# Attention output computed transposed, and GpSimd's indexed DMAs written out one by one, in a chain of chunked attention and two expert layers

## The chip, the cores and the metric

The kernel runs on one core of one Trainium2 chip. The metric is the device time of one execution in microseconds. The engines work side by side, each on its own queue: TensorE (PE, with its weight loads shown apart as PEld), VectorE (DVE), ScalarE (ACT), GpSimd (POOL) and SyncE (SP), which here only starts DMAs. They meet through semaphores.

## What is computed

Three layers run one after the other, each on the output of the last:

```
# attention, per batch (4) and head (8), 768 time steps, width 48
S_re, S_im = a_t * (S_re, S_im) (complex), S_re += k_t v_t^T
y_t = q_t . S_re
x = y as (4*768) rows of 8*48 = 384
# expert layer 1: logits = x @ w_gate + bias[modality]; one expert of 8 per row
out[row] = gate * (relu(x[row] @ w1[e]) @ w2[e])          # w1 384x1024, w2 1024x384
# expert layer 2: noisy logits, the two best experts per row, weighted and added
```

All of it is in f32. The expert layers' large products are split into high and low parts (three products of type fp32r for one f32 product).

## The kernel before

**Attention** (`attention_phase`) cuts time into 8 chunks of 96 steps. It goes through the batches two at a time (`NU` = 2 passes, `UB` = 2 batches a pass), so a pass has 16 chunk steps. Ahead of each pass the decays are normalised and multiplied up along the chunk (`scan`, on VectorE and GpSimd), and scaled q and k are transposed by TensorE into `QT` and `KT` (line 619). The decays of the second pass are normalised and scanned during the chunk steps of the first, on VectorE, ScalarE and GpSimd: steps 1 to 8 take one slice of the normalisation each, steps 9 to 15 take seven links of the scan each.

One chunk step n, on TensorE, in the order of its queue before the change:

- `scores(n + 1)`, line 634: for each of 8 heads K^T against Q^T, a 96x96 product, into the two banks `SC`. VectorE multiplies it by the causal mask into `P` (line 552).
- `logits` of step n - 2, line 677: three products of 96 rows of x against 8 gate columns, after ScalarE has copied the transposed rows into `xT` (line 439).
- `outputs_and_states(n)`: for each head two products added in PSUM, P against V (line 648) and Q^T against the state Z (line 650). The stationary operand is 96 rows by 96 columns, the moving one 96 by 48; the result `Y` has time in its partitions. Then for each head K against V into `W` (line 660), which VectorE adds to Z (`sum_state`, line 562).
- `rows_transposed(n - 1)`, line 670: three transposes of `xrow`.

An f32 product is two passes of the array in the trace (an x16 group is 8 products); a transpose is one. The state goes from `sum_state` over a swap of its halves by two DMAs (`swap_state`, lines 223 and 224) and two VectorE operations (lines 570 and 576) to Z, used two steps later. `KN`, the scaled k of a step, has one buffer: `load_k` (line 231) comes on SyncE's queue behind the swap and waits until TensorE has finished the last `W`. `V` and `xrow` have two buffers. ScalarE copies Y to `xrow` (line 454); SyncE stores it to memory.

**Expert layers** (`expert_phase`). After the routing (VectorE, and TensorE at line 1001) the rows lie in tiles of 128 of one expert each: 31 tiles in layer 1, 55 in layer 2. For each tile GpSimd gathers x by the tile's row numbers, TensorE transposes it (line 1011), multiplies by w1 (line 1024), transposes h (line 1049), multiplies by w2 (line 1040), VectorE scales the result into `y` and GpSimd scatters it. In layer 2 the rows that are already in the output are gathered first into `part` and added (line 1408), so that gather has to wait for the scatter of the tile before. GpSimd works in a loop with a register as the tile number, so it first copies a column of the index table `idx` to `ixg` or `ixs` (lines 928, 939), lets a wait settle, and starts the DMA with the copy. In layer 1 it also gathers the noise rows of layer 2 into `nz` and copies them to `NZ`.

Of the kernel before, what the change touches and what calls it, by code (L numbers as in the profile page):

```python
# [16 lines left out]
N = B * S  # L17
# [17 lines left out]
def attention_phase(nc, q, k, v, a_re, a_im, w_gate, x_dram, k_dram, L, WL, s_exp, experts):  # L35
# [17 lines left out]
    HG = H // 2  # L53
    STEPS = NC * UB
    BANKS = 4

    with ExitStack() as ctx:
# [6 lines left out]
        def sem(name):  # L64
# [16 lines left out]
        GT = sb("GT", [W2, 4, 128])  # L81
# [5 lines left out]
        xT = room_sq[:, 0:DM * C // 128].rearrange("p (k c) -> p k c", c=C)  # L87
        Zt, Zd = [room_sq[0:W2, DM * C // 128 + i * DM:DM * C // 128 + (i + 1) * DM].rearrange("p (h d) -> p h d", d=D)
                  for i in range(2)]
# [7 lines left out]
        wg = sb("wg", [128, 3, NE])  # L97
# [36 lines left out]
        s_yf = sem("s_yf")  # L134
        s_x = sem("s_x")
# [54 lines left out]
        def _(sp):  # L190
            sp.dma_start(wg[:], w_gate.rearrange("(k p) e -> p k e", p=128)).then_inc(s_wg, 16)

            def store(u, n):
                g, (c, bl) = u * STEPS + n, chunk_of(n)
                sp.wait_ge(s_yf, g + 1)
                sp.dma_start(x_v[(u * UB + bl) * NC + c], xrow[:, g % 2]).then_inc(s_xo[g % 2], 16)
# [38 lines left out]
            load_v(0, 0)  # L235
            for u in range(NU):
# [7 lines left out]
                for n in range(STEPS):  # L244
# [4 lines left out]
                    if n:  # L249
                        store(u, n - 1)  # L250
# [15 lines left out]
                store(u, STEPS - 1)  # L266
# [51 lines left out]
        def _(g):  # L318
            g.memset(ident[:], 0.0).then_inc(s_init, 1)
# [64 lines left out]
        def _(act):  # L384
# [24 lines left out]
            for u in range(NU):  # L409
# [26 lines left out]
                def rows_of_x(n):  # L436
                    nonlocal ring
                    act.wait_ge(s_t, ring + 1)
                    act.activation(xT.rearrange("p a b -> p (a b)"), T[ring % BANKS][:, 0:3 * C], ACT.Copy).then_inc(s_tf, 1)
                    ring += 1  # L440
# [7 lines left out]

                for n in range(STEPS):
                    g = u * STEPS + n  # L450
                    act.wait_ge(s_y, g + 1)
                    if g >= 2:
                        act.wait_ge(s_xo[g % 2], 16 * (g // 2))
                    act.activation(xrow[:, g % 2], Y[0:C, 0:DM], ACT.Copy).then_inc(s_yf, 1)
                    if n >= 2:
                        gate_rows(n - 2)
                    if n:
                        rows_of_x(n - 1)
                    if u + 1 < NU:
                        for i in norms_at(n):  # L460
                            squares(u + 1, i)
                            root(u + 1, i)
                gate_rows(STEPS - 2)
# [4 lines left out]
        def _(dve):  # L468
# [30 lines left out]
            for u in range(NU):  # L499
# [42 lines left out]
                if u:  # L542
                    dve.wait_ge(s_x, STEPS * u)
                dve.memset(Z[:], 0.0).then_inc(s_z0, 1)
# [49 lines left out]
        def _(pe):  # L594
# [11 lines left out]
            for u in range(NU):  # L606
# [31 lines left out]
                def outputs_and_states(n):  # L638
# [6 lines left out]
                    for h in range(H):  # L645
                        if h % HG == 0:
                            pe.wait_ge(s_p, 2 * g + 1 + h // HG)
                        pe.matmul(Y[0:C, h * D:(h + 1) * D], P[:, h // HG, h % HG, :], V[:, g % 2, h, :],  # L648
                                  start=True, stop=False)
                        last = pe.matmul(Y[0:C, h * D:(h + 1) * D], QT[:, column(n, h), :], Z[:, bl, h, :],  # L650
                                         start=False, stop=True)
                    last.then_inc(s_y, 1)
                    if n >= STATE_STEPS:
                        pe.nop().then_inc(s_x, 1)
                        return
# [8 lines left out]
                def rows_transposed(n):  # L664
# [4 lines left out]
                    for i in range(3):  # L669
                        last = pe.transpose(t[:, i * C:(i + 1) * C], xrow[:, g % 2, i * 128:(i + 1) * 128], ident[0:C, 0:C])  # L670
                    last.then_inc(s_t, 1)

                def logits(at):
                    t = bank()
                    pe.wait_ge(s_tf, at)
                    for i in range(3):
                        last = pe.matmul(t[0:C, 0:NE], xT[:, i, :], wg[:, i, :], start=(i == 0), stop=(i == 2))
                    last.then_inc(s_t, 1)

                rows = {}  # L680
                if u == 0:
                    pe.wait_ge(s_wg, 16)
# [3 lines left out]
                for n in range(STEPS):  # L686
                    if n + 1 < STEPS:
                        scores(n + 1)
                    if n >= 2:
                        logits(rows[n - 2])  # L690
                    outputs_and_states(n)
                    if n:
                        rows_transposed(n - 1)
                        rows[n - 1] = ring
                logits(rows[STEPS - 2])
                rows_transposed(STEPS - 1)
                logits(ring)
# [27 lines left out]
def expert_phase(nc, layer, P, cols, L, x_in, WL, WLr, WH, s_w, experts, x_out, modality=None, bias=None,  # L725
# [14 lines left out]
    with ExitStack() as ctx:  # L740
# [65 lines left out]
        ixg = sb("ixg", [128, 1], U32)  # L806
        ixs = sb("ixs", [128, 1], U32)
# [23 lines left out]
        s_settle = sem("s_settle")  # L831
        s_i0 = sem("s_i0")
        s_xg = sem("s_xg")
        s_ixg = sem("s_ixg")
        s_ixs = sem("s_ixs")
# [9 lines left out]
        if first:  # L845
# [4 lines left out]
            nz = sb("nz", [128, NE])  # L850
# [3 lines left out]
            s_ty, s_yt, s_lg, s_le, s_nz, s_nc = [sem(n) for n in ("s_ty", "s_yt", "s_lg", "s_le", "s_nz", "s_nc")]  # L854
# [39 lines left out]
        def _(g):  # L894
# [12 lines left out]
            if first:  # L907
# [3 lines left out]
                g.memset(nz[:], 0.0).then_inc(s_i0, 1)  # L911
# [11 lines left out]
            def settle():  # L923

                g.sem_inc(s_settle, 1)

            def gather(t):
                g.tensor_copy(ixg[:], idx[:, bass.ds(t, 1)]).then_inc(s_ixg, 1)  # L928
                g.wait_ge(s_ixg, t + 1)
                settle()  # L930
                g.indirect_dma_start(out=xg[:], out_offset=None, in_=x_in,  # L931
                                     in_offset=bass.IndirectOffsetOnAxis(ap=ixg[:], axis=0),
                                     bounds_check=N - 1, oob_is_err=False).then_inc(s_xg, 16)

            def scatter_part(t, later):

                if later:
                    g.wait_ge(s_sc, 16 * t)
                g.tensor_copy(ixs[:], idx[:, bass.ds(t, 1)]).then_inc(s_ixs, 1)  # L939
                if first:  # L940
                    if later:
                        g.wait_ge(s_nz, 16 * t)
                        g.tensor_copy(NZ[:, bass.ds(t - 1, 1), :], nz[:].unsqueeze(1)).then_inc(s_nc, 1)
                        g.wait_ge(s_nc, t)
                    g.wait_ge(s_ixs, t + 1)
                    settle()
                    g.indirect_dma_start(out=nz[:], out_offset=None, in_=noise,
                                         in_offset=bass.IndirectOffsetOnAxis(ap=ixs[:], axis=0),
                                         bounds_check=N - 1, oob_is_err=False).then_inc(s_nz, 16)
                else:  # L950
                    if later:
                        g.wait_ge(s_y, t)
                    g.wait_ge(s_ixs, t + 1)
                    settle()
                    g.indirect_dma_start(out=part[:], out_offset=None, in_=x_out,
                                         in_offset=bass.IndirectOffsetOnAxis(ap=ixs[:], axis=0),
                                         bounds_check=N - 1, oob_is_err=False).then_inc(s_pg, 16)

            def scatter(t):
                g.wait_ge(s_ixs, t + 1)  # L960
                g.wait_ge(s_y, t + 1)
                settle()
                g.indirect_dma_start(out=x_out, out_offset=bass.IndirectOffsetOnAxis(ap=ixs[:], axis=0),
                                     in_=y, in_offset=None,
                                     bounds_check=N - 1, oob_is_err=False).then_inc(s_sc, 16)

            def tile(t, later, ahead):
                scatter_part(t, later)
                if ahead:
                    g.wait_ge(s_tx, t + 3)  # L970
                    gather(t + 3)
                scatter(t)
# [519 lines left out]
```

## Time and profile before

| | us |
|---|---|
| median of 3 runs | 1685.45 (1682.73 to 1686.42) |
| the profiled execution, its own time | 1680.12 |
| its span, first to last instruction | 1678.3 |
| mean granted TensorE clock, as a share of 2.4 GHz | 0.848 |
| TensorE busy | 1327.6 (79%) |
| VectorE busy | 794.2 (47%) |
| GpSimd busy | 614.8 (37%) |
| ScalarE busy | 429.6 (26%) |

The stages, in us from the start of the span: preparation of the first pass to 181, its 16 chunk steps to 366, the rest of the scan and the preparation of the second pass to 434, its chunk steps to 614, layer 1 to 1034 (its tiles from 664), layer 2 to 1678 (its tiles from 1101). A TensorE record runs from start to a modelled end and overlaps the next one, so the cost of a pass is read from the distance of two starts, not from a record's length.

### The profile page before, as it was taken

Reading aid. Unit: us, or ns where it says so; the run is one execution under the profiler, and the core shown is the slowest. Engines: PE = TensorE matmul, PEld = TensorE weight load, DVE = VectorE, ACT = ScalarE, POOL = GpSimd, SP = SyncE. Lnnn points to the kernel's source line nnn. Section 1 sums busy time; section 2 is a strip of 40 time slices with the busy share of each in tenths; the row PEclk is TensorE's granted clock in tenths of the full one; section 3 lists DMA queues with packets and bytes.
Section 4 is the critical chain, followed back from the end, with each engine's and each line's share of the span. In section 5 each row is a group of like instructions: output and inputs, shape, how many; then the busy total and the mean of one; then the engine's idle time right before and its main releaser. Section 6 shows DMA issues by size and latency. Waiting matters only on the chain. (4 is left out here: it accounts for less than half of the span.)

```text
span 1678.3 us, 27803 instructions
## 1 busy us (share of the span) xinstructions
PE 1327.6 (79%) x7697; PEld 1214.5 (72%) x7698; DVE 794.2 (47%) x1325; ACT 429.6 (26%) x819; POOL 614.8 (37%) x1011
## 2 busy tenths in 40 slices
PE   0005789975799965799999983579999999999997
PEld 0004689963799954689999973468788787888996
DVE  7989477989422236442222242972424424242221
ACT  3007312017200022222233322322222222222221
POOL 2768312778300000343333321043434434343332
PEclk9999855558855555899999987789999999999999
DMA  6002463212372230211111022412232331311110
GB/s 229 0 0 85 131 222 71 56 38 78 126 238 68 70 108 26 90 38 38 31 38 38 25 78 79 150 35 92 94 134 59 118 126 50 126 50 60 53 47 6
DMA packets 105782, 134.40 MB, mean 80 GB/s; under 512 B 60630, under 2 KB 82861, under 8 KB 105216
## 3 DMA queue, kind: packets, MB, share of 16 engines
q1 hardware_dynamic: 90208, 95.83, 18.1%
q0 software_dynamic: 15520, 37.89, 7.2%
q8 instruction: 29, 0.48, 0.1%
q14 instruction: 25, 0.20, 0.0%
HBM read 100.66 MB, written 35.78 MB: 81 GB/s over the span
## 5 line engine op out<-in xcount | busy, mean ns | idle before, releaser
L1040 PE MATMUL G<-WH,hH 128*128 x688 | 240.2, 349 | 25.3 <-issue 15.3
L1024 PE MATMUL G<-WH,xH 128*128 x516 | 217.1, 421 | 27.1 <-DVE xL L1388 9.8
L1040 PE MATMUL G<-WH,hL 128*128 x688 | 232.7, 338 | 0.0
L1040 PE MATMUL G<-WLr,hH 128*128 x688 | 232.7, 338 | 0.0
L1024 PE MATMUL G<-WLr,xH 128*128 x516 | 208.3, 404 | 0.0
L1024 PE MATMUL G<-WH,xL 128*128 x516 | 207.9, 403 | 0.0
L1129 ACT ACTIVATE hH<-TH 128x512 fp32r<-128x512 f32 x172 | 93.5, 596 | 375.4 <-PE TH L1049 375.4
L1134 ACT ACTIVATE room<-G 128x512 f32<-128x512 f32 x172 | 102.8, 598 | 294.6 <-PE G L1024 294.6
L1388 DVE TENSOR_TENSOR xL<-TX,xH 128x384 fp32r<-128x384 f32 x86 | 47.9, 557 | 253.9 <-ACT xH L1124 252.3
L1040 PEld LDWEIGHTS G<-WH,hH 128*128 128x128 f32 x688 | 129.3, 188 | 31.2 <-issue 31.1
L1024 PEld LDWEIGHTS G<-WH,xH 128*128 128x128 f32 x516 | 100.1, 194 | 50.7 <-issue 30.0
L1408 DVE SCALAR_TENSOR_TENSOR room<-G,smap,part 128x384 f32<-128x384 f32 x55 | 34.0, 618 | 213.4 <-DMA part<-out_dram,ixs 114.9
L648 PE MATMUL Y<-V,P 96*96 96x48 f32 x512 | 127.4, 347 | 2.9 <-DMA V<-in_v_dram 2.3
L1040 PEld LDWEIGHTS G<-WLr,hH 128*128 128x128 f32 x688 | 129.5, 188 | 0.0
L1040 PEld LDWEIGHTS G<-WH,hL 128*128 128x128 f32 x688 | 129.2, 188 | 0.0
L650 PE MATMUL Y<-Z,QT 96*96 96x48 f32 x512 | 127.2, 346 | 0.0
L1395 DVE TENSOR_TENSOR hL<-TH,hH 128x512 fp32r<-128x512 f32 x172 | 110.7, 685 | 31.8 <-ACT hH L1129 31.5
L931 POOL DMA_INDIRECT xg<-x,ixg x86 | 91.6, 1065 | 74.5 <-POOL ixg L928 73.2
L1024 PEld LDWEIGHTS G<-WH,xL 128*128 128x128 f32 x516 | 99.8, 193 | 24.5
L1024 PEld LDWEIGHTS G<-WLr,xH 128*128 128x128 f32 x516 | 100.4, 195 | 20.4
L344 POOL TENSOR_TENSOR sq<-X,Gd 96x384 f32<-96x384 f32 x28 | 23.6, 841 | 248.4 <-DVE X L562 248.4
L648 PEld LDWEIGHTS Y<-V,P 96*96 96x96 f32 x512 | 106.5, 266 | 3.1 <-DMA V<-in_v_dram 2.4
(235 smaller groups left out, 2418.2 us busy)
## 6 DMA issues: line engine op xcount, KB each, us to landing
WL<-in_moe_w_dram SPq DMA_DIRECT2D x26, 1536.0 KB, 6.8
k_scaled<-stage SPq DMA_DIRECT2D x32, 288.0 KB, 2.1
KN<-k_scaled SPq DMA_DIRECT2D x28, 288.0 KB, 3.7
WL<-in_a_re_dram SPq DMA_DIRECT2D x16, 288.0 KB, 5.2
WL<-in_a_im_dram SPq DMA_DIRECT2D x16, 288.0 KB, 5.8
WL<-in_q_dram SPq DMA_DIRECT2D x2, 2304.0 KB, 11.2
WL<-in_k_dram SPq DMA_DIRECT2D x2, 2304.0 KB, 13.6
V<-in_v_dram SPq DMA_DIRECT2D x32, 144.0 KB, 3.7
```

The lines of the kernel that those rows point to most:

```text
L344: g.tensor_tensor(Zd, X[:], Gd[:, bl * H:(bl + 1) * H, c:c + 1].to_broadcast([W2, H, D]), ALU.mult).then_inc(s_zd, 1)
L648: pe.matmul(Y[0:C, h * D:(h + 1) * D], P[:, h // HG, h % HG, :], V[:, g % 2, h, :], start=True, stop=False)
L650: last = pe.matmul(Y[0:C, h * D:(h + 1) * D], QT[:, column(n, h), :], Z[:, bl, h, :], start=False, stop=True)
L931: g.indirect_dma_start(out=xg[:], out_offset=None, in_=x_in, in_offset=bass.IndirectOffsetOnAxis(ap=ixg[:], axis=0), bounds_check=N - 1, o ...
L1024: m = pe.matmul(G1[j][:], x[:, k * 128:(k + 1) * 128], w[:, bass.ds(slot, 1), at], start=(n == 0), stop=(n == 3 * KD - 1))
L1040: m = pe.matmul(G2[:, 0:DM], x[:, k * 128:(k + 1) * 128], w[:, bass.ds(slot, 1), at], start=(n == 0), stop=(n == 3 * KF - 1))
L1129: act.activation(hH[:, j * 512:(j + 1) * 512], TH[j][:], ACT.Copy).then_inc(s_hh, 1)
L1134: act.activation(h[:, j * 512:(j + 1) * 512], G1[j][:], ACT.Relu).then_inc(s_h, 1)
L1388: dve.tensor_tensor(xL[:], TX[:, 0:DM], xH[:].bitcast(F32), ALU.subtract).then_inc(s_xt, 1)
L1395: dve.tensor_tensor(hL[:, at], TH[j][:], hH[:, at].bitcast(F32), ALU.subtract).then_inc(s_ht, 1)
L1408: dve.scalar_tensor_tensor(out=y, in0=G2[:, 0:DM], scalar=w, in1=part[:], op0=ALU.mult, op1=ALU.add).then_inc(s_y, 1)
```

## The change

**Attention.** The two products of an output change operands: V (96x48) and Z (96x48) are now stationary, P and Q^T (96x96) move. The result has the head's 48 columns in its partitions and time along the bank; even heads go to PSUM partitions 0 to 47, odd heads to 64 to 111, by which the built instruction addresses one half of the array's columns for each. ScalarE copies Y in two parts (48 partitions each) into one of two buffers `YT`, laid over `sq` and `GT` and cleared by VectorE once a pass (two more memsets of 128x384). From YT TensorE makes the rows of x (four transposes instead of three) and the logits (four products instead of three), now next to each other; ScalarE copies the rows to `xrow`, and SyncE stores them one step later than before. The gate weights are loaded in two parts into cleared room.

TensorE's queue in the first pass, around the end of one step's outputs. Before:

```order
L650 MATMUL Y<-Z,QT 96x48
L660 MATMUL W<-V,KN 96x48 x8
L670 MATMUL T<-ident,xrow 128x96 x3
L634 MATMUL S<-QT,KT 96x96 x8
L677 MATMUL T<-wg,sq 96x8 x3
L648 MATMUL Y<-V,P 96x48
```

After (`GT` or `sq` is YT):

```order
L673 MATMUL Y<-QT,Z 48x96
L683 MATMUL W<-V,KN 96x48 x8
L693 MATMUL T<-ident,GT 96x112 x4
L700 MATMUL T<-wg,GT 96x8 x4
L656 MATMUL S<-QT,KT 96x96 x8
L672 MATMUL Y<-P,V 48x96
```

The logits moved ahead of the scores, so that the scores stand directly before the outputs.

ScalarE's queue in the same place, one step of the first pass with its slice of the normalisation. Before:

```order
L454 ACTIVATE xrow<-Y 96x384
L446 ACTIVATE L<-T 96x8
L439 ACTIVATE sq<-T 128x288
L396 ACTIVATE stage<-WL 128x576
L397 ACTIVATE stage<-WL 128x576
L402 ACTIVATE stage<-stage 128x576
```

After:

```order
L474 ACTIVATE sq<-Y 48x384 x2
L456 ACTIVATE xrow<-T 96x384
L465 ACTIVATE L<-T 96x8
L410 ACTIVATE stage<-WL 128x576
L411 ACTIVATE stage<-WL 128x576
L416 ACTIVATE stage<-stage 128x576
```

One copy became two, and the slice of the normalisation now stands behind the copy of the logits, which follow the transposes on TensorE.

**Expert layers.** GpSimd's loop is written out. Each indexed DMA reads its column of `idx` in place, so the copies and the settling waits are gone; the noise is gathered straight to `NZ`. GpSimd's queue in the loop of layer 2, one tile, before:

```order
L939 COPY ixs<-idx 128x1
L953 REGISTER_ALU
L955 DMA part<-out_dram,ixs 128x384
L970 REGISTER_ALU
L928 ISA
L928 COPY ixg<-idx 128x1
L929 REGISTER_ALU
L931 DMA xg<-x,ixg 128x384
L963 DMA out_dram<-room,ixs 3072x384
```

After, two tiles:

```order
L954 DMA part<-out_dram,idx 128x384
L943 DMA xg<-x,idx 128x384
L959 DMA out_dram<-room,idx 3072x384
L954 DMA part<-out_dram,idx 128x384
L943 DMA xg<-x,idx 128x384
L959 DMA out_dram<-room,idx 3072x384
```

The order of the three DMAs of a tile is the same, and so are the waits for `y`, for the scatter before and for the transposes of x.

The core of the diff:

```
-                    act.activation(xrow[:, g % 2], Y[0:C, 0:DM], ACT.Copy).then_inc(s_yf, 1)
-                    if n >= 2:
-                        gate_rows(n - 2)
+                    for o in range(2):
+                        at = slice(ODD * o, ODD * o + D)
+                        last = act.activation(YT[g % 2][at], Y[at, 0:HP * C].rearrange("p (h c) -> p h c", c=C), ACT.Copy)
+                    last.then_inc(s_yf, 1)
                     if n:
                         rows_of_x(n - 1)
+                        gate_rows(n - 1)
...
+                dve.wait_ge(s_sc, NST * (u + 1))
+                for buf in YT:
+                    dve.memset(buf, 0.0)
                 dve.memset(Z[:], 0.0).then_inc(s_z0, 1)
...
-                        pe.matmul(Y[0:C, h * D:(h + 1) * D], P[:, h // HG, h % HG, :], V[:, g % 2, h, :],
-                                  start=True, stop=False)
-                        last = pe.matmul(Y[0:C, h * D:(h + 1) * D], QT[:, column(n, h), :], Z[:, bl, h, :],
-                                         start=False, stop=True)
+                        p, o = divmod(h, 2)
+                        to = Y[ODD * o:ODD * o + D, p * C:(p + 1) * C]
+                        pe.matmul(to, V[:, g % 2, h, :], P[:, h // HG, h % HG, :], start=True, stop=False)
+                        last = pe.matmul(to, Z[:, bl, h, :], QT[:, column(n, h), :], start=False, stop=True)
...
-                    for i in range(3):
-                        last = pe.transpose(t[:, i * C:(i + 1) * C], xrow[:, g % 2, i * 128:(i + 1) * 128], ident[0:C, 0:C])
+                    for p in range(HP):
+                        last = pe.transpose(t[0:C, p * 128:p * 128 + YR], YT[g % 2][0:YR, p, :], ident[0:YR, 0:YR])
...
-                    pe.wait_ge(s_tf, at)
-                    for i in range(3):
-                        last = pe.matmul(t[0:C, 0:NE], xT[:, i, :], wg[:, i, :], start=(i == 0), stop=(i == 2))
+                    for p in range(HP):
+                        last = pe.matmul(t[0:C, 0:NE], YT[g % 2][0:YR, p, :], wg[0:YR, p, :],
+                                         start=(p == 0), stop=(p == HP - 1))
...
             def gather(t):
-                g.tensor_copy(ixg[:], idx[:, bass.ds(t, 1)]).then_inc(s_ixg, 1)
-                g.wait_ge(s_ixg, t + 1)
-                settle()
...
+            for t in range(NT):
                 if first:
+                    noise_rows(t)
                 else:
+                    rows_so_far(t)
+                if t + 3 < NT:
                     gather(t + 3)
                 scatter(t)
```

## Rows read from the trace of the kernel before

**Rows 1.** The page: busy tenths and granted clock in 40 slices of the span.

```profile
PE   0005789975799965799999983579999999999997
PEclk9999855558855555899999987789999999999999
```

**Rows 2.** Windows by stage: PE, PEld, DVE, ACT, POOL busy (x), PEclk, DMA share, GB/s.

```profile
181.00:366.00 185.00, 173.06 (x1133) 169.62 (x1133) 137.23 (x283) 29.92 (x71) 73.01 (x190) 0.54 0.40 111
...
434.00:614.00 180.00, 173.91 (x1135) 172.90 (x1135) 39.98 (x75) 15.39 (x48) 11.76 (x14) 0.53 0.41 113
...
1101.00:1678.00 577.00, 541.28 (x2912) 481.89 (x2912) 199.55 (x245) 146.80 (x274) 227.71 (x272) 0.99 0.23 76
```

**Rows 3.** Timeline of TensorE, one step of the second pass: start, us, operation, count.

```profile
500.27 0.70 PE L670 MATMUL T<-ident,xrow 96*128 96x96 f32 x3
500.77 2.77 PE L634 MATMUL S<-QT,KT 96*96 96x96 f32 x16
503.33 1.02 PE L677 MATMUL T<-wg,sq 128*96 128x8 f32 x6
504.20 0.53 PE L648 MATMUL Y<-V,P 96*96 96x48 f32 x2
...
509.33 2.76 PE L660 MATMUL W<-V,KN 96*96 96x48 f32 x16
```

**Rows 4.** Timeline of TensorE, the first steps of the first pass.

```profile
188.27 1.56 PE L634 MATMUL S<-QT,KT 96*96 96x96 f32 x16
189.67 0.29 PE L648 MATMUL Y<-V,P 96*96 96x48 f32 x2
...
194.29 1.56 PE L660 MATMUL W<-V,KN 96*96 96x48 f32 x16 [1.78 <-DMA KN<-k_scaled]
195.68 0.43 PE L670 MATMUL T<-ident,xrow 96*128 96x96 f32 x3
```

**Rows 5.** Timeline of SyncE's DMA queue in the same steps.

```profile
189.05 0.64 SPq L223 DMA_DIRECT2D XS<-X  x1
...
190.35 0.58 SPq L231 DMA_DIRECT2D KN<-k_scaled  x1
```

**Rows 6.** Windows around the granted clock (columns as in rows 2).

```profile
435.10:438.40 3.30, 3.30 (x23) 3.30 (x22) 1.11 (x2) 0.00 (x0) 0.00 (x0) 0.50 0.63 139
438.50:448.60 10.10, 8.66 (x103) 8.54 (x101) 3.61 (x7) 0.97 (x2) 0.84 (x1) 1.00 0.30 67
449.00:600.00 151.00, 148.69 (x935) 148.60 (x934) 33.82 (x63) 11.94 (x37) 10.92 (x13) 0.50 0.44 125
643.00:655.00 12.00, 12.00 (x58) 12.00 (x58) 9.15 (x25) 0.00 (x0) 0.00 (x0) 0.50 0.00 0
...
1066.50:1069.80 3.30, 3.30 (x17) 3.30 (x17) 3.12 (x4) 1.91 (x1) 0.00 (x0) 0.50 0.49 131
1070.00:1073.00 3.00, 3.00 (x30) 3.00 (x28) 2.60 (x9) 0.66 (x1) 0.00 (x0) 1.00 1.05 382
300.00:354.00 54.00, 54.00 (x342) 54.00 (x340) 50.03 (x153) 3.85 (x12) 44.34 (x137) 0.50 0.28 64
```

**Rows 7.** Timeline of TensorE, transposes of the preparation.

```profile
176.44 1.51 PE L619 MATMUL T<-ident,stage 128*96 128x128 f32 x12 [2.08 <-POOL stage L313]
```

**Rows 8.** Timeline of VectorE, one step of the first pass.

```profile
242.83 0.46 DVE L477 TENSOR_SCALAR stage<-stage 128x576 f32<-128x576 f32 x1 [3.02 <-ACT stage L402]
...
250.30 1.01 DVE L552 TENSOR_TENSOR P<-S,mask 96x384 f32<-96x384 f32 x2
```

**Rows 9.** Timeline of GpSimd, one tile of layer 2.

```profile
1284.40 0.18 POOL L939 COPY ixs<-idx 128x1 uint32 x1 [1.71 <-DMA out_dram<-room,ixs]
1285.47 1.05 POOL L955 DMA_INDIRECT part<-out_dram,ixs  x1 [0.89 <-POOL ixs L939]
```

**Rows 10.** Waits of VectorE in the tiles of layer 2: us in total, times, longest.

```profile
DVE room L1408 <- DMA part<-out_dram,ixs: 114.9, 26, 7.8
```

**Rows 11.** Groups by line: busy us, mean ns.

```profile
L544 DVE MEMSET Z<- 96x768 f32 x2 | 1.4, 698 | 0.2
```

## What the change was expected to do

> **What bounds the kernel now.** I read the busy tenths and the clock first, then windows by stage, then the timelines of single chunk steps, then the waits of the expert tiles. In [rows 1] TensorE is busy at 9 tenths almost everywhere from the fifth slice on, but in two stretches, slices 6 to 9 and 12 to 16, which are the chunk steps, the granted clock is 0.5: the lower of the two levels, 1.2 GHz. [rows 2] say the same by stage: each run of 16 chunk steps takes 180 to 185 us with TensorE busy 173 to 174 of them at a mean clock of 0.53 or 0.54, while the tiles of layer 2 run at 0.99. In the second pass nothing else works much (VectorE 40 of 180 us), so TensorE's passes at 1.2 GHz are its time. [rows 3] give them: scores 16 passes from 500.77 to 503.33, 0.160 each; logits 6 in 0.87; outputs 32 from 504.20 to 509.33, 0.160 each; W 16 passes of 0.160, 2.56; transposes 3 in 0.50. Sum 11.62 us. [rows 4] give the same at 2.4 GHz: scores (189.67 - 188.27) / 16 = 0.087, W the same.
>
> The cost of a pass does not depend on what moves as long as the stationary side is wide: 8 columns cost 0.145, 48 cost 0.160 and 96 cost 0.160, all behind a weight load of 96 columns. Where more moves than is loaded, the moving side counts: the transposes of [rows 7] load 96 columns, move 128, and 12 starts span 1.51 - 0.30 (about one record), 0.110 each at 2.4 GHz against 0.087. So for half the columns loaded and 96 moved I expect the price of 96 moved.
>
> **Why the clock may move.** In [rows 6] the scores alone, 96 columns moving behind 96 loaded, run dense from 435.1 to 438.4 at 0.50, and right behind them the clock is 1.00. The routing products with 110 columns moving behind 128 loaded run dense from 1066.5 to 1069.8 at 0.50, and at 1070 the clock is 1.00. But the routing products of layer 1, 62 columns behind 128, are dense for 12 us at 0.50 (643 to 655) and nothing rises, and in 151 us of chunk steps (449 to 600), records busy 98%, nothing rises either. In those steps scores alternate with outputs and W that move 48 columns behind 96 loaded, and with the logits. After the change the outputs move 96 columns as the scores do, and by the new order the scores stand directly before them: each step then has 2.56 + 5.13 = 7.7 us of passes like those ahead of the rise at 438. The other side: the clock falls where TensorE pauses. At 445 to 449 outputs of the old kind are followed by a wait of 1.5 us and W; the rise of 438 ends there.
>
> The Trainium skill, "TensorE: Matmul & The Clock Gate", Part 1, says that sustained activity of TensorE releases the clock and an idle stretch takes it back, and its advice is to keep the engine busy without gaps. Taken by the busy records, that speaks against any gain here: the engine is busy 98% before and would be after, so the level would not change; the trace disagrees with that reading, since 98% busy went with 0.50 for 151 us. What it would give is the first rival below.
>
> **Parts of the sum, second pass.** At 2.4 GHz TensorE's step is scores 1.40, outputs 32 x 0.087 = 2.78, W 1.39, logits now 8 passes at about 0.08 = 0.64, transposes 4 with 112 columns at 0.096 to 0.105 = 0.4: 6.6 us. But the chain of KN is longer: the last W ends near 188.35, the swap is issued at 189.05, KN at 190.35 behind it on the same queue, and the next W starts at 194.29 [rows 4, 5]. That is 5.95, and with the W itself 1.39, 7.35 us a step. KN is late next, with 0.7 us of pause each step, and the clock fell behind a pause at 449. At 1.2 GHz the step is 2.56 + 5.13 + 2.56 + 8 x 0.145 + 4 x 0.187 = 12.15. I take a fifth of the steps' time at the low level: 0.8 x 7.35 + 0.2 x 12.15 = 8.3 us. The window of 935 passes at 73 a step holds 12.8 steps of 11.8 us [rows 6]; ten of them are undisturbed by the expert weights' loads: 10 x (11.62 - 8.3) = 33 us saved. The steps before (a fall at 449, then three loads of 3 MB that share the DMA engines with V, KN and the swap) I give 1 us each, 4, and the last, which has no W, 2. Sum -39.
>
> **Outputs on half the array.** No row shows a product addressed to half of the columns. From below: two heads' passes run beside each other, 2.56 us instead of 5.13 at 1.2 GHz. From above: the load of 48 columns (half of 0.160) is not hidden and adds to a pass, 0.240, 7.7 us. I take no difference, as the nearest row, the scores with 96 moving, costs what the outputs cost now. At 2.4 GHz even half would be hidden behind KN.
>
> The skill's "TensorEngine Tiling", Key Properties, says that different tiles load and multiply in parallel, but that a change of the tiling mode drains TensorE. Heads alternate between two places with four passes each, so 7 of 32 passes could hide: 1.1 us a step at 1.2 GHz; the two drains a step speak against. No row here shows either; the bounds above contain it.
>
> **First pass.** Steps 1 to 8 also carry the normalisation. [rows 8]: the mask at 250.30 is 12.0 us after the one before; VectorE waits 3.02 us for ScalarE's root, whose squares wait for the copies behind TensorE's transposes. The loop goes over two steps: half a mask 0.5, scores 2.56, logits 0.9, outputs 5.13, W 2.56, transposes 0.6, then copies, squares, root and normalisation with the turn, about 11.8. At 2.4 GHz with KN late and the logits now ahead of the squares: 0.5 + 1.4 + 2.8 + 1.7 (KN) + 1.4 + 1.1 + 11.8 = 20.7, 10.3 us a step; at 1.2 GHz TensorE's own 12.15 rules. The pauses are longer here, so I take half and half, 11.2: 8 x 0.8 = 6 us saved. Steps 9 to 15: VectorE is busy 50.0 of 54 us in [rows 6], the rest are hand-overs of the scan to GpSimd; a faster TensorE brings nothing. So the first pass is bound by VectorE, and -6 stands beside -39.
>
> **Added.** Two memsets of 384 columns per pass, half of Z's 0.70 each [rows 11], stand on VectorE ahead of the first mask: 4 x 0.35 = +1.4. The last store of x now comes after transposes and copy, +1.5 at the end of the attention. ScalarE gets one copy more a step (0.5), with over 8 us idle in a step of the second pass: nothing. The cleared gate room and its loads lie far ahead of their use: nothing.
>
> **GpSimd.** [rows 9]: between the landing of a scatter and the start of the next gather lie the copy, 0.18, and 0.89 more. The static instruction list still has a register move before each indexed DMA, so I expect most of the 0.89 to be the DMA's own start-up; gone are copy and settling, 0.3 a tile. From below: nothing on the path; from above: all of 1.07. VectorE waited for `part` in 26 tiles [rows 10]; TensorE itself pauses 577 - 541 = 36 us in layer 2 [rows 2], mostly behind the expert changes, where scatter and gather chase each other for a few tiles. About 10 tiles at 0.3: -3 (0 to -28 with 26 x 1.07). Layer 1 waits for none of it; its GpSimd work is hidden behind TensorE.
>
> **Sum**: -39 - 6 + 1.4 + 1.5 - 3 = -45 on the profiled 1680.1, so 1635. The median of the runs lies 5.3 above that execution, so 1640.
>
> **Rivals.**
>
> 1. *The clock stays at 1.2 GHz.* For it: a pause each step; the low level lasted through 151 us; no row shows what the clock does behind products with 48 columns loaded. Against: the two rises in [rows 6]. Then a step is 12.15 instead of 11.62 in 14 steps of the second pass, +7.4, in the first +0.15 in 8 steps, +1, the added 2.9, GpSimd -3: +8, 1693. This is the slower side; it decides if outputs cost 0.160 a pass or more. If heads overlap by 7 passes, 28 x -1.1 turns it into about -15 in the second pass and nothing in the first: 1677.
> 2. *The clock stays at 2.4 GHz throughout and little waits.* Second pass 7.35 in 10 steps, -43, with -10 around them, first pass 8 x 1.7 = -14, GpSimd -8: -72 after additions, 1613. Against it: the fall at 449 after 1.5 us of pause, and the KN wait that comes with each fast step.
> 3. *Half-array outputs are dear*, 0.240 a pass at 1.2 and 0.13 at 2.4 GHz: a fast step is 6.6 + 1.4 = 8.0, beyond KN; with the low level a third of the time, (2 x 8.0 + 14.7) / 3 = 10.2: -14 in ten steps, -12 in all: 1673. If the clock stays low too, it is 14 x 3.1 = +43, 1728.
>
> **Chances.** Forecast 0.56 (own range 1622 to 1658), rival 2 0.14, rival 1 0.10 dear side and 0.08 with overlap, rival 3 0.09 and 0.03 with the low clock. 1606 to 1690 leaves about 0.05 below and 0.1 above. 0.2% of the time, 3.4 us, is what a measurement of this kernel can tell from no change. Faster: 0.56 + 0.14 + 0.07 + 0.07 = 0.84; slower 0.11; within 0.05.
>
> **What would show it.** The clock rows of slices 12 to 16: eights or nines would confirm, fives are rival 1. The start distances of the passes of an output: 0.160 or 0.087 as taken, less if heads overlap, more if loads show. TensorE's wait before W named KN. Steps of 10 to 11 us in the first pass, with VectorE above 9 tenths. In layer 2, the distance from a scatter's landing to the next gather: 0.8 as taken, near zero if the wait was the copy's. The forecast is wrong if the clock falls at the pause before W in every step, or if the outputs, not KN, bound the fast step.

## The result, and the profile after

| | before | after |
|---|---|---|
| median, us | 1685.2 (1682.73 to 1686.42, 4 runs) | 1641.81 (1638.6 to 1645.86, 4 runs) |
| the profiled execution | 1680.12 | 1638.6 |
| its span | 1678.3 | 1636.7 |
| mean granted clock | 0.848 | 0.85 |

The ratio is 0.9746, with an interval of 0.9721 to 0.977. The time was forecast at 1640. It came out there by another way, and by luck, as two errors of nearly equal size cancelled: the step that carried most of the sum, the rise of TensorE's clock, did not take place. The page of the kernel after, busy tenths and granted clock in 40 slices, which answers to [rows 1]:

```profile
PE   0005678874589955899999974469999999999997
PEclk9999855557855555899999997679999999999999
```

Both stretches of chunk steps still stand at fives. Windows by stage of the kernel after (columns as in [rows 2]):

```profile
181.00:366.00 185.00, 152.25 (x1184) 143.97 (x1184) 137.10 (x281) 40.64 (x88) 72.63 (x187) 0.53 0.39 111
435.00:595.00 160.00, 149.06 (x1184) 142.34 (x1184) 40.24 (x75) 26.23 (x65) 11.77 (x14) 0.54 0.47 127
450.00:590.00 140.00, 133.75 (x1020) 128.03 (x1021) 34.82 (x65) 21.86 (x54) 10.93 (x13) 0.50 0.50 136
...
1080.00:1628.00 548.00, 535.62 (x2912) 481.82 (x2912) 198.83 (x245) 146.24 (x274) 201.55 (x163) 0.99 0.25 80
```

The second pass of chunk steps fits into 160 us instead of 180, at the same low clock. The products of layer 2 run from 1080.8 to 1628.2, 547.4 us; before they ran from 1101.7 to 1669.8, 568.1. By the first and last start of each stage in the two traces, the 41.6 us of span divide into 21.1 in the second pass, 20.7 in the products of layer 2 and 1.5 in those of layer 1; against them the second pass begins 1.4 us later than before, and the hand-overs between the stages take 0.4 more together.

Where the second pass got shorter is seen in one step. Timeline of TensorE after (start, us, operation, count), to be held against [rows 3]:

```profile
499.62 2.85 PE L656 MATMUL S<-QT,KT 96*96 96x96 f32 x16
502.40 0.57 PE L672 MATMUL Y<-P,V 96*48 96x96 f32 x4
502.75 0.54 PE L673 MATMUL Y<-QT,Z 96*48 96x96 f32 x4
503.07 0.56 PE L672 MATMUL Y<-P,V 96*48 96x96 f32 x4
...
505.17 2.80 PE L683 MATMUL W<-V,KN 96*96 96x48 f32 x16
507.76 0.95 PE L693 MATMUL T<-ident,GT 112*96 112x112 f32 x4
508.50 1.34 PE L700 MATMUL T<-wg,GT 112*96 112x8 f32 x8
509.69 1.57 PE L656 MATMUL S<-QT,KT 96*96 96x96 f32 x8
```

The step is 509.69 - 499.62 = 10.1 us. Its 32 passes of outputs start between 502.40 and 504.87 and take 2.56 us, not 5.13. The groups tell why: four passes in 0.57 us, where four in a row at 0.160 with a record of 0.37 would give 0.85. Pass by pass, an even head's and an odd head's start 13 to 35 ns apart and the next two 0.160 us after them. The two halves of the array work fully beside each other, although the two passes of such a pair stand four places apart in the queue. Of the 2.57 us saved, about 0.4 are lost in two gaps (ahead of the outputs and ahead of W) and 0.56 in the longer transposes (0.74 instead of 0.50) and logits (1.19 instead of 0.87). That leaves the 1.5 us by which the step fell from 11.6.

### The profile page after: what moved, and what is told of

The parts are those of the page before. It is cut to its first block and busy times, and to the rows that moved or that the text cites. A ratio compares the mean times of both kernels' runs of the same rounds, so it can differ in the third digit from the quotient of the medians.

```text
span 1636.7 us, 26944 instructions
## 1 busy us (share of the span) xinstructions
PE 1274.7 (78%) x7793; PEld 1156.0 (71%) x7794; DVE 796.1 (49%) x1329; ACT 450.7 (28%) x851; POOL 573.5 (35%) x809
## 5 line engine op out<-in xcount | busy, mean ns | idle before, releaser
L1027 PE MATMUL G<-WH,hH 128*128 x688 | 239.8, 349 | 10.1 <-DVE hL L1382 10.1
L943 POOL DMA_INDIRECT xg<-x,idx x86 | 107.7, 1253 | 225.8 <-PE TX L998 110.4
L954 POOL DMA_INDIRECT part<-out_dram,idx x55 | 78.2, 1422 | 141.7 <-DMA out_dram<-room,idx 131.5
L959 POOL DMA_INDIRECT out_dram<-room,idx x55 | 56.5, 1028 | 180.9 <-DVE room L1395 175.9
```

What stands on the lines that cost most here:

```text
L943: g.indirect_dma_start(out=xg[:], out_offset=None, in_=x_in, in_offset=at_rows(t), bounds_check=N - 1, oob_is_err=False).then_inc(s_xg, 16)
L959: g.indirect_dma_start(out=x_out, out_offset=at_rows(t), in_=y, in_offset=None, bounds_check=N - 1, oob_is_err=False).then_inc(s_sc, 16)
L1027: m = pe.matmul(G2[:, 0:DM], x[:, k * 128:(k + 1) * 128], w[:, bass.ds(slot, 1), at], start=(n == 0), stop=(n == 3 * KF - 1))
```

## The experiments

The chips of the experiments ran the kernel before in 1677 to 1679 us, so ratios are compared, not microseconds. The kernel after was timed on the first chip only.

**Each half of the change alone.** First the new attention with the old expert layers, then the reverse.

```
attention_phase of after  +  expert_phase of before       # attention_only
attention_phase of before +  expert_phase of after        # gpsimd_only
```

> The attention of the changed kernel with the expert layers of the kernel before. Theory (the outputs and the transposed rows give about half, GpSimd's part the other half): the second pass's step stays at 10.1 us and the attention ends at about 594.6 us; layer 2 stays at 568.1 us; 1660 to 1667 us, that is 19 to 25 under the kernel before. Rival (the recorded sum, GpSimd 3 of 43): within 5 us of the changed kernel, 1637 to 1647.

Measured: 1660.73 against 1677.95 us, ratio 0.989 (0.9871 to 0.9908), 17 us less.

> The attention of the kernel before with the expert layers of the changed kernel. Theory: the attention ends at about 614.4 us as before, layer 2's products take 547.4 instead of 568.1 us, layer 1's 356.6 instead of 358.1; 1660 to 1667 us. Rival (the recorded -3): 1680 to 1684. If the two parts help or hinder one another, the two gains don't add up to the 43.4 us of the whole change.

Measured: 1660.35 against 1677.95, ratio 0.9901 (0.9884 to 0.9918), 18 us less. Windows of TensorE (us, busy, clock, DMA share, GB/s), the first of the new attention alone, the second of the new GpSimd code alone:

```profile
450.00:590.00 140.00, 133.58 (x1006) 0.50 0.49 135
```

```profile
1100.00:1647.00 547.00, 535.23 (x2911) 0.99 0.25 80
```

In the first the steps are 10.1 us at 0.50 and layer 2 takes as long as before; in the second layer 2 is done in 547 us and the attention ends at 616.5. Each part brings its gain without the other, and they are about equal. The two ratios multiply to 0.979, the whole change gave 0.9746 (0.9721 to 0.977) on its own chip: some 8 us more (4 to 12 by the interval). Three of them are seen in the two traces, and they are the clock's: in the kernel after, TensorE ran at 0.94 from 434 to 440 us and at 1.00 from 440 to 447, with the new attention alone at 0.68 and 0.50. Its first seven steps took 66.8 us instead of 63.8, the pass 161.8 instead of 158.8; the steps behind them are alike. The kernel with wider moves for W (below), whose later steps are those of the kernel after, stood at 0.9792 on its chip, so nothing but the one measurement on the first chip says that the parts give more together than alone. What made the rest there stays open.

**The copies back, the loop still written out.**

```
+ g.tensor_copy(ixs[:], idx[:, t:t + 1]).then_inc(s_ixs, 1)
+ g.wait_ge(s_ixs, t + 1)
+ g.sem_inc(s_settle, 1)
- g.indirect_dma_start(out=part[:], ..., in_offset=at_rows(t), ...)
+ g.indirect_dma_start(out=part[:], ..., in_offset=at_rows(ixs), ...)    # xg, the noise and the scatter likewise
```

> The changed kernel with GpSimd still written out tile by tile, but with the copies of a tile's indices put back ahead of its gathers and scatter (the copy for the part and the scatter at its old place, before the wait for the products' end). Theory: it is the copies that are held while VectorE works, so nearly all of the 20.7 us in layer 2 comes back: the copy at a change of expert takes about 1.6 us again and the gather behind it 3.4; 1655 to 1663 us. Rival: it is the loop's own register work and branches, and the copies cost only their 0.2 us each: 1640 to 1648 us.

Measured: 1659.2 us, ratio 0.9888 (0.9871 to 0.9904). The products of layer 2 take 1649.2 - 1081.4 = 567.8 us, against 568.1 before: the whole gain comes from taking out the copies with their waits, and the loop itself cost nothing. The delay reaches TensorE, which bounds the stage. These are its waits ahead of the products with w2 (us in total, times, longest; `issue` means that the profile names nothing that ended them), first before, then with the copies put back; in the kernel after there are none of this kind:

```profile
PE G L1040 <- issue: 15.3, 16, 1.5
```

```profile
PE G L1043 <- issue: 14.9, 16, 1.6
```

What a copy does is seen where an expert changes. Timelines of the kernel before, GpSimd first, then VectorE:

```profile
1196.90 1.61 POOL L939 COPY ixs<-idx 128x1 uint32 x1 [1.72 <-DMA out_dram<-room,ixs]
1199.41 3.39 POOL L955 DMA_INDIRECT part<-out_dram,ixs  x1 [0.89 <-POOL ixs L939]
...
1196.71 1.76 DVE L1378 CAST WH<-WL  x1 [2.25 <-issue]
1198.51 3.36 DVE L1380 TENSOR_TENSOR WLr<-WL,WH  x1
```

And the same place after:

```profile
1174.67 1.77 POOL L954 DMA_INDIRECT part<-out_dram,idx  x1 [2.42 <-DMA out_dram<-room,idx]
1176.75 3.06 POOL L943 DMA_INDIRECT xg<-x,idx  x1 [0.31 <-issue]
...
1173.77 1.76 DVE L1365 CAST WH<-WL  x1 [2.19 <-issue]
1175.57 3.36 DVE L1367 TENSOR_TENSOR WLr<-WL,WH  x1
```

Before, a copy of 128 numbers met VectorE's cast of a slice of the weights and took 1.61 us instead of 0.18 ([rows 9]); it ended with the cast. So the gather of `part` started 0.9 us into the subtraction behind it and took 3.39 instead of 1.05. After, the gather starts 0.9 us ahead of the subtraction and ends 0.87 us into it, and only the gather of x, which is needed three tiles later, is held. The copies put back show the old picture; here the copy ends with the first of two subtractions in a row:

```profile
1103.96 1.64 POOL L946 COPY ixs<-idx 128x1 uint32<-128x1 uint32 x1 [1.61 <-DMA out_dram<-room,ixs]
1106.51 3.25 POOL L970 DMA_INDIRECT part<-out_dram,ixs  x1 [0.91 <-POOL ixs L946]
...
1102.21 6.62 DVE L1186 TENSOR_TENSOR WLr<-WL,WH 128x3072 fp32r<-128x3072 f32 x2
```

From scatter to scatter, six tiles of layer 2 take 12.2 to 12.4 us in the kernel before and with the copies put back, and 9.5 to 9.9 after: 16.6 of the 20.8 us by which the 54 distances became shorter. The other tiles give the rest. The Trainium skill, "SBUF — State Buffer", section "SBUF: two separate sides", says that GpSimd and some of VectorE's operations share a pair of ports, which the one that starts first holds for its whole instruction while the other is blocked. The copy that ends with the cast agrees.

**All heads on one half of the array.** This kernel leaves out half of the attention's result: the even heads' results are overwritten by the odd ones'.

```
- to = Y[ODD * o:ODD * o + D, p * C:(p + 1) * C]
+ to = Y[0:D, p * C:(p + 1) * C]
- ... act.activation(YT[g % 2][at], Y[at, 0:HP * C]...
+ ... act.activation(YT[g % 2][at], Y[0:D, 0:HP * C]...
```

> The changed kernel with the odd heads' products addressed to the same partitions 0 to 47 as the even ones', so that all 32 passes of a step's outputs use one half of the array's columns (the odd heads' results take the place of the even ones' and both copies read them; that part of the output is another). Theory: the halves were the gain, so 32 passes take 5.1 instead of 2.56 us and the second pass's step 12.6 instead of 10.1, +31 us in 12 to 13 steps: 1668 to 1676 us. Rival 1: the order of the operands was the gain and the halves are none: 1638 to 1646 us. Rival 2: the chip counts the passes' moving columns, and 7.7 us of passes with 96 columns in a row lift the clock to 2.4 GHz as forecast: steps near 8.3 us, 1618 to 1640 us.

Measured: 1633.43 us in 2 runs, ratio 0.9735 (0.9716 to 0.9754). By the ratio it can't be told from the kernel after on the first chip; its trace ends the attention 8.4 us earlier (586.2 against 594.6). The time lies in the second rival's range. Windows over all engines (busy PE, PEld, DVE, ACT, POOL, then the clock), and two timeline rows of scores:

```profile
538.00:550.00 12.00, 11.53 (x131) 10.94 (x130) 3.70 (x8) 2.29 (x6) 1.68 (x2) 1.00 0.41 94
550.00:562.00 12.00, 10.62 (x68) 10.45 (x69) 2.85 (x6) 1.62 (x4) 0.84 (x1) 0.58 0.41 92
...
565.31 1.58 PE L656 MATMUL S<-QT,KT 96*96 96x96 f32 x16
...
572.33 2.76 PE L656 MATMUL S<-QT,KT 96*96 96x96 f32 x16
```

The forecast's mechanism shows here: with the outputs unbroken on one half for 5.1 us, TensorE reaches 2.4 GHz and falls back in turns. The last nine distances from mask to mask on VectorE are 7.5, 11.5, 11.8, 6.7, 7.0, 7.3, 12.9, 6.7 and 10.2, 9.1 in the mean, where the forecast had 8.3. Between 450 and 590 us the mean clock is 0.78; after the change it is 0.50. With operands of 96 partitions the two gains exclude each other: the halves beside each other save 2.5 us a step at the low level, and with them the clock does not rise.

**Evens first, then odds.**

```
+ pe.wait_ge(s_p, 2 * g + 2)      # one wait for both halves of P, instead of one each
- for h in range(H):
+ for h in [*range(0, H, 2), *range(1, H, 2)]:
```

> The changed kernel with the heads' products issued evens first, then odds: the same 32 passes on the same halves, but 16 of one half and then 16 of the other. Theory: the halves run beside each other only as far as the queue lets an odd head's pass start while an even one's is under way; with 16 passes of one half ahead, there is no partner, so the outputs take about 5.1 us instead of 2.56, and the clock rises in part as it did with all on one half; ratio 0.966 to 0.976. Rival: the passes of the other half are taken out of order however far behind they stand: 2.56 us, clock at 1.2 GHz, ratio 0.972 to 0.978.

Measured: 1654.41 us in 2 runs (1648.47 and 1660.35), ratio 0.9863 (0.982 to 0.9907). The passes did what the theory said. TensorE's timeline:

```profile
539.46 0.56 PE L671 MATMUL Y<-P,V 96*48 96x96 f32 x2
...
541.41 0.56 PE L671 MATMUL Y<-P,V 96*48 96x96 f32 x4
541.73 0.56 PE L672 MATMUL Y<-QT,Z 96*48 96x96 f32 x4
542.09 0.53 PE L671 MATMUL Y<-P,V 96*48 96x96 f32 x2
...
544.14 2.80 PE L682 MATMUL W<-V,KN 96*96 96x48 f32 x16
```

The first odd pass starts only beside the thirteenth of 16 even ones, four places ahead of its turn; four pairs overlap and 24 passes stand alone. The ratio missed the 0.966 to 0.976: steps of 12.0 us at 1.2 GHz, and the clock rose in a few of them only (0.60 in the mean from 450 to 590 us), although the outputs took 4.7 us here and stood directly behind the scores.

**Wider moves for W.**

```
- pe.matmul(W[0:W2, h * D:(h + 1) * D], KN[:, h, :], V[:, g % 2, h, :], ...)
+ pe.matmul(W[0:W2, h * D:two * D], KN[:, h, :], V[:, g % 2, h:two, :]..., ...)    # two = min(h + 2, H)
```

> The changed kernel, but each of W's products takes the values of two heads (96 columns moved instead of 48); the next product writes over the surplus 48, so W is the same. A pass of W takes 0.160 us with its 96-column load as before, so at 1.2 GHz nothing gets longer. Theory A (the clock rises when enough columns are moved in a stretch; with the halves beside each other a step's 64 passes last too short a time for it, and W's half-width moves are what is missing): stretches of the second pass reach 2.4 GHz, with steps of 6 to 7.5 us among those of 10.1; the attention ends 15 to 35 us earlier, ratio to the kernel before 0.953 to 0.966. Theory B (it is the long unbroken row of passes of one half that lifts the clock, not the columns moved): no change, ratio 0.972 to 0.978, clock 1.2 GHz all along 450 to 590 us.

Measured: 1642.47 us, ratio 0.9792 (0.9776 to 0.9808). Theory A fell: steps of 10.1 us at 0.50, nothing rose from 450 us on. The ratio is just above theory B's range.

**The first pass's wait for the root.** ScalarE's squares and root go ahead of the two copies, and GpSimd's sum of the squares ahead of its product for the state.

```
+ squares(u + 1, i); root(u + 1, i)        # moved up, ScalarE
  rows_of_x(n - 1); gate_rows(n - 1)
- squares(u + 1, i); root(u + 1, i)
```

> The changed kernel with ScalarE's squares and root for the next unit issued ahead of the two copies for the chunk before, and GpSimd's sum of the squares ahead of its product for the state. In the first pass VectorE waits 3 us a step for the root. Theory: eight steps of the first pass go from 12.0 us to what TensorE needs at 1.2 GHz, 10.1, so 12 to 16 us less: ratio 0.965 to 0.969. Rival: the state's chain through GpSimd's product is what sets the step, and a product 1.4 us later gives it back: ratio 0.973 to 0.980.

Measured: 1627.85 us, ratio 0.9708 (0.9692 to 0.9724). Waits of VectorE from 205 to 300 us (total, times, longest), first after, then with early norms:

```profile
DVE stage L496 <- ACT stage L416: 31.3, 8, 10.2
```

```profile
DVE stage L497 <- ACT stage L417: 16.5, 7, 10.5
```

Besides the first wait of some 10 us, which is not touched, 3.0 us a step went to 1.0, and the steps from 12.0 to 10.1, TensorE's own pace at 1.2 GHz; the attention ends 13.8 us earlier by the trace. ScalarE's and GpSimd's queues were changed together, so which of the two held the step is not shown. On the same chip it is 14.6 us faster than the kernel with wider moves, whose later steps are those of the kernel after. The ratio stands a little above the range named.

**Both.** 

> Both edits of the two kernels with wider moves for W and with early norms. Theory: the first pass goes to VectorE's own 9 us a step in the stretches at 2.4 GHz; the gains add or more: ratio 0.935 to 0.955. If W's columns don't lift the clock, the ratio is that of the early norms alone.

Measured: 1629.65 us, ratio 0.9708 (0.9691 to 0.9725): early norms alone.

**Rows of zeros.** The operands of scores, outputs and W are extended to 128 partitions.

```
- QT = sb("QT", [W2, 128, C])
+ QT_all = sb("QT", [128, 128, C]); QT = QT_all[0:W2]      # KT, V, P, KN and Z likewise, rows 96 to 127 cleared once
- pe.matmul(SC..., KT[:, col, :], QT[:, col, :], ...)
+ pe.matmul(SC..., KT_all[:, col, :], QT_all[:, col, :], ...)
```

> The changed kernel with the operands of the scores, the outputs and W extended from 96 to 128 partitions by rows of zeros (cleared once in the first 60 us, in which TensorE has no work; the results are the same, the number of passes and columns too). Theory A (what lifts the clock is how much of the array works without a gap, rows included: all heads on one half lifted it by an unbroken 5.1 us of outputs, 96-column moves for W with a gap of 0.2 us ahead of each row of passes did not): the second pass runs mostly at 2.4 GHz, a step of 7 to 8 us instead of 10.1 and then waits for the load of keys (KN); the attention ends 20 to 40 us earlier; ratio to the kernel before 0.950 to 0.966. Theory B (rows of zeros count for nothing, or only the length of an unbroken row of passes counts): clock at 1.2 GHz from 450 to 590 us, ratio 0.972 to 0.980.

Measured: 1613.8 us, ratio 0.9617 (0.9601 to 0.9633). The page's clock and the window of the second pass:

```profile
PEclk9999667767968866999999986689999999999999
...
450.00:571.00 121.00, 97.18 (x1054) 0.77 0.57 158
```

The clock rises in both passes, and the ratio lies in theory A's range. From mask to mask the last nine steps take 7.8, 7.4, 6.3, 9.9, 5.9, 8.2, 7.2, 10.1 and 5.9 us, 7.6 in the mean. The first pass stays at 12.0 us a step at a clock of 0.7, as VectorE waits for the root there.

**Full rows with early norms.**

> The same with the early norms of the first pass (squares and root on ScalarE ahead of the copies for the chunk before, GpSimd's sum of the squares ahead of its product for the state). Early norms alone took the first pass to TensorE's own pace at 1.2 GHz (10 to 11 us a step). Theory A: with the clock up the first pass goes on to VectorE's 9 to 9.5 us a step in part; ratio 0.935 to 0.955. Theory B: ratio 0.966 to 0.973 as with early norms alone.

Measured: 1599.59 us, ratio 0.9534 (0.951 to 0.9558), in theory A's range. The first pass did not go on to 9 or 9.5 us a step, though: six of its steps took 10.1 as before. From 222 to 270 us VectorE is busy 47.3 of 48 us and TensorE 32.9 at a clock of 0.84, where with early norms alone TensorE was busy 47.0 and VectorE 41.0 at 0.50. So 10.1 us is nearly the same bound of two engines, and VectorE's is the one left. The waits of TensorE from 435 to 500 us, which led to the last experiment:

```profile
PE Y L681 <- DMA V<-in_v_dram: 13.3, 3, 5.2
PE W L692 <- DMA KN<-k_scaled: 4.0, 1, 4.0
```

**Full rows on the kernel before.**

> The kernel before the change with the operands of its scores, outputs and W extended to 128 partitions by rows of zeros, as in the changed kernel with full rows. It tells whether the clock needs the changed order of the outputs (96 columns moved a pass instead of 48). Theory A (the outputs of before move 48 columns behind a load of 96, so they work too little whatever the rows): the clock stays at 1.2 GHz in most of the second pass, steps of 11.6 us, ratio 0.985 to 1.002. Theory B (the rows alone do it): clock up in much of the second pass, 15 to 35 us saved, ratio 0.979 to 0.991 - and then the changed order has no part in it.

Measured: 1643.95 us, ratio 0.9799 (0.9771 to 0.9826), at the fast end of theory B's range. TensorE's window:

```profile
450.00:570.00 120.00, 111.64 (x932) 0.72 0.55 157
```

So the clock did not need the changed order of the outputs: the old one, 48 columns moved behind 96 loaded, had 0.72 with 128 partitions. The changed order with GpSimd's part is another 1.9% below it, of which GpSimd's part alone had given 1.0.

**The loads of expert weights spread over eleven steps**, on top of full rows and early norms.

```
- elif u + 1 == NU and 1 <= n <= RW:                        # two loads at each of steps 1, 2, 3
+ elif u + 1 == NU and n % 2 and n <= 4 * RW - 1:           # one load at each of steps 1, 3, ..., 11
```

> The changed kernel with full rows and early norms, and the six loads of the expert weights in the second pass issued at steps 1, 3, 5, 7, 9 and 11 instead of two each at steps 1, 2 and 3. In the run with full rows and early norms three steps (455, 468 and 481 us) waited 5.5, 5.3 and 3.4 us for the chunk's values, whose load stood behind 1.5 MB of weights. Theory: these steps fall from 12.4 to 13.9 us to 8 or 9; 10 to 15 us less, ratio 0.943 to 0.950. Rival: the swap of the state's halves and the load of keys wait for the weights in the later steps instead and take it back: ratio 0.950 to 0.956.

Measured: 1585.11 us (1580.69 to 1590.93), ratio 0.946 (0.9434 to 0.9485), in the theory's range and the fastest version here: 5.4% below the kernel before, about 2.9% below the one after by the ratios. The page's clock, the window of the second pass (all engines) and TensorE's waits in it:

```profile
PEclk9999968767779858999999995699999999999999
...
423.00:537.00 114.00, 96.17 (x1184) 90.92 (x1182) 38.89 (x74) 25.17 (x62) 11.75 (x14) 0.90 0.63 176
...
PE W L692 <- DMA KN<-k_scaled: 11.4, 8, 2.0
PE Y L681 <- DMA V<-in_v_dram: 3.3, 4, 1.2
```

The pass takes 114 us instead of 180 in the kernel before. The wait ahead of W for the keys, which the forecast had put next in line, is now the one that is left.

## Why the forecast held, and where it did not

- **The rise of the clock (-39).** This step failed. Slices 12 to 16 read fives, and behind 450 us no step of the second pass got shorter by the clock. The argument from [rows 6] was that scores and outputs would stand in one unbroken row of 7.7 us. It rested on outputs of 5.13 us, and they took 2.56. With all heads on one half the row of 7.7 us existed, and the clock rose, as the argument said. But such a row is neither sure to lift the clock nor needed for it: evens first had one of 7.4 us at 1.2 GHz (2.7 + 4.7) and a mean of 0.60, and the kernel before with rows of zeros had no such row and 0.72. The Trainium skill, "TensorE: Matmul & The Clock Gate", Part 1, says that activity releases the clock. The busy records of this case don't tell the levels apart: from 450 to 570 us the kernel before was busy 117.7 us at 0.50, and with rows of zeros 111.6 us at 0.72.
- **Outputs on half the array (taken as no difference).** This is the term that was mis-sized, and it took the clock with it. The lower bound, 2.56 us, was the measured value. I chose the nearest row by shape; but that row, the scores, is no case of two products on different halves and says nothing on them. Rival 1's variant had 7 passes beside others (and its 1677 goes by 14 steps, not by the 28 that it names); in fact all 16 pairs ran side by side. The Trainium skill, "TensorEngine Tiling (Array Packing)", Key Properties, says that different tiles can work in parallel, and here they do. It also says that a change of the tiling mode drains TensorE. The trace agrees: the outputs start 2.78 us after the first of 16 scores of 0.160 (2.56), so 0.2 us are lost there and as much ahead of W, where the kernel before had no such gap.
- **Sum of the second pass.** 1.5 us a step by the halves came in place of 3.3 by the clock; 21.1 in all against 39, or 18.1 with the new attention alone, where the first steps missed the stretch at 2.4 GHz.
- **KN late next at 7.35 us a step.** Not seen in the kernel after, whose waits for it came to 0.6 us from 450 to 590; its one long wait for KN, 3.46 us ahead of the W at 448.35, came behind steps at 2.4 GHz. Seen once the clock was up: 7.6 us a step with full rows, and KN named in the waits.
- **First pass (-6).** It failed: steps of 12.0 before and after. The working let the loop over root and normalisation shrink with TensorE's clock to 10.3 us; with full rows and a clock of 0.7 it was still 12.0. What sets it is the order of ScalarE's and GpSimd's queues, and changing both gave steps of 10.1.
- **Added (+2.9).** About right: the second pass began 1.4 us later, and from the attention's end to the first product of layer 1 it took 50.3 us instead of 49.5.
- **GpSimd (-3, bounds 0 to -28).** Mis-sized: 20.7 in layer 2. The sum took a copy at its usual 0.18 us and multiplied by tiles. The cost lay in the few copies that met VectorE's work on the weights, 1.61 us each, and pushed a gather from ahead of the next long operation to behind its start. What I did expect held: ahead of `part` and the scatter about 0.8 us remain from the wait's end to the DMA's start.

The total was near by luck: two errors, 18 us too much for the second pass and 18 too little for GpSimd, cancelled.

## What to carry to other kernels

A gain from a higher clock must not be added before the work that keeps the engine busy has been re-timed: what shortens that work can keep the clock from rising. A tiny instruction on GpSimd should be priced by its longest instance beside VectorE's long operations, not by its mean, when a DMA stands behind it. And where the granted clock is low through a dense stretch, filling unused partitions of the operands with zeros is worth a run: here it added nothing to the price of a pass. Scores, outputs and W were filled together, so which of them needs it is not shown.

## What the runs showed of the hardware

- Products with a 48-column stationary side, on different halves of the array's columns, ran in pairs 13 to 35 ns apart and 0.160 us a pair at 1.2 GHz. A partner started four places ahead of its turn in the queue; with 16 passes of one half in front, it started only beside the last four.
- The same number of passes and columns with 128 partitions instead of 96 kept its price (with the loads spread, W's 16 passes took 1.40 us at 2.4 GHz; 1.39 in [rows 4]), while the granted clock of the second pass went from 0.50 to 0.77. What exactly the chip weighs is not settled by these runs.
- A copy of 128x1 on GpSimd took 1.61 us under a cast on VectorE instead of 0.18, and an indexed DMA of layer 2 3.39 us, in the kernel after up to 4.15, beside VectorE's subtraction of weights instead of 1.03 to 1.05.
- The second of two indexed DMAs in a row starts 0.30 us after the first has ended; one that waits for a scatter's landing starts 0.85 us behind it.
